# y copies ahead of the mix parts at chunk ends, two sums of a second attention a slot later, and the 1/sum tables on ScalarE

**Trace summary.** One profiled execution on the slowest core, in us unless ns is written; L12 is line 12 of the kernel. 1 busy time (PEld: TensorE's weight loads), 2 busy tenths in 40 slices (PEclk: granted clock), 3 DMA queues, 4 the chain that ended last, 5 costly groups with the idle time before them and its releaser, 6 DMA issues.

```text
span 1576.5 us, 24844 instructions
## 1 busy us (share of the span) xinstructions
PE 1556.8 (99%) x9330; PEld 1436.2 (91%) x9330; DVE 1116.2 (71%) x1968; ACT 708.5 (45%) x1412; POOL 176.6 (11%) x193
## 2 busy tenths in 40 slices
PE   9999999999999999999999999999999999999999
PEld 6899999999999999999988888888888889999999
DVE  4555668877898778887855587557765685667666
ACT  4665567455675557655622243224421252233223
POOL 2654331000100001014300000000000000000000
PEclk9999999999999999999999999999999999999999
DMA  8343323332544335257566666766666667877866
GB/s 270 115 128 114 81 86 104 120 119 86 176 138 146 119 101 175 85 207 252 203 238 213 235 201 188 240 229 223 184 232 224 214 206 252 301 269 245 292 204 221
DMA packets 132518, 293.15 MB, mean 186 GB/s; under 512 B 13472, under 2 KB 41136, under 8 KB 132400
## 3 DMA queue, kind: packets, MB, share of 16 engines
q1 hardware_dynamic: 120560, 249.08, 49.9%
q0 software_dynamic: 11840, 42.48, 7.0%
HBM read 239.61 MB, written 51.90 MB: 185 GB/s over the span
## 4 chain that ended last, share of the span: by engine, by line
PE 87%; DVE 10%; ACT 1%; issue 1%; DMA 1%; POOL 0%; DVEq 0%; ACTq 0%; POOLq 0%
PE acc L1026 11%; PE side L813 9%; PE h L813 9%; PE side L814 9%; PE side L815 9%; PE h L815 9%; PE h L814 9%; PE acc L1030 6%; PE acc L813 5%; PE acc L815 5%; PE acc L814 5%; DVE piece L1466 2%; DVE mixed L1466 2%; DVE floats L1684 1%; DVE g L1466 1%
## 5 line engine op out<-in xcount | busy, mean ns | idle before, releaser
L1026 PE MATMUL acc<-g,w 128*128 128x288 f32 x1792 | 272.3, 294 | 0.0
L1026 PEld LDWEIGHTS acc<-g,w 128*128 128x128 f32 x1792 | 249.0, 188 | 0.0
L813 PE MATMUL h<-attn,mixed 128*128 128x288 f32 x512 | 157.8, 308 | 6.6 <-DVE g L1466 3.6
L1164 ACT ACTIVATE g<-floats 128x288 fp32r<-128x288 f32 x192 | 85.3, 444 | 171.2 <-DVE floats L1684 119.6
L1352 ACT ACTIVATE rows_b<-side 128x512 f32<-128x512 f32 (+1 forms) x60 | 33.4, 556 | 285.6 <-PE side L815 285.6
L1030 PE MATMUL acc<-g,w 128*128 128x288 f32 x896 | 156.3, 296 | 0.4 <-DVE g L1466 0.4
L815 PE MATMUL h<-attn,mixed 128*128 128x288 f32 x512 | 151.0, 295 | 0.0
L814 PE MATMUL h<-attn,mixed 128*128 128x288 f32 x512 | 150.9, 295 | 0.0
L1030 PEld LDWEIGHTS acc<-g,w 128*128 128x128 f32 x896 | 131.2, 188 | 0.8 <-DVE g L1466 0.8
L1164 ACT ACTIVATE piece<-floats 128x512 fp32r<-128x512 f32 (+3 forms) x217 | 128.6, 616 | 4.8 <-PE side L815 2.9
L1466 DVE TENSOR_TENSOR g<-floats,g 128x288 fp32r<-128x288 f32 x192 | 87.4, 455 | 50.5 <-ACT g L1164 49.1
(11 more groups left out here) (292 smaller groups left out, 3934.1 us busy)
## 6 DMA issues: line engine op xcount, KB each, us to landing
ring<-w_scratch SPq DMA_DIRECT2D x90, 512.0 KB, 4.4
wring<-d_scratch SPq DMA_DIRECT2D x168, 256.0 KB, 3.0
ring_c<-w_scratch SPq DMA_DIRECT2D x60, 512.0 KB, 4.0
w_scratch<-piece POOLq DMA_DIRECT2D x36, 512.0 KB, 3.8
floats<-w_in SPq DMA_DIRECT2D x64, 256.0 KB, 3.1
ring_b<-w_scratch SPq DMA_DIRECT2D x30, 512.0 KB, 5.1
d_scratch<-piece POOLq DMA_DIRECT2D x42, 256.0 KB, 3.7
ring<-d_scratch SPq DMA_DIRECT2D x42, 256.0 KB, 2.9
```

The costliest lines, as they stand in the source:

```text
L813: pe.matmul(dst, w[0], x[0], start=start, stop=False, **kw)
L1026: pe.matmul(acc[:, m, 0:CH], w2[:, j, x, m * P:(m + 1) * P], g[:, s % 2, 0, :], start=False, stop=False)
L1164: return nc.scalar.activation(dst, src, ACT.Copy, **kw)
```

**Timings so far.**

| | before |
|---|---|
| median of 3 runs | 1577.51 us |
| range of the runs | 1576.84 to 1579.14 us |
| profiled execution, its own time | 1578.34 us |
| its span | 1576.5 us |
| TensorE (PE) busy | 1556.8 us, 99% |
| VectorE (DVE) busy | 1116.2 us, 71% |
| ScalarE (ACT) busy | 708.5 us, 45% |
| GpSimd (POOL) busy | 176.6 us, 11% |
| TensorE in the chain that ended last | 87% |
| VectorE in the chain | 10% |

**Reference program.**

```python
def sm_attn(qq, kk, vv):
    s = scale * np.matmul(qq, kk.transpose(0, 1, 3, 2))
    s = s - np.max(s, axis=-1, keepdims=True)
    a = np.exp(s)
    a = a / (np.sum(a, axis=-1, keepdims=True) + 1e-09)
    return np.matmul(a, vv)
p_packed = sm_attn(p, k, v)            # first attention
out = sm_attn(q, p_packed, p_packed)   # second attention
x = out.transpose(0, 2, 1, 3).reshape(B * S, H * D)
h = x @ w_in                           # 512 -> 2048
x = (np.maximum(h, 0.0) + alpha * np.minimum(h, 0.0)) @ w_out
g = x @ w_gate                         # 512 -> 1536
y = (g * (1.0 / (1.0 + np.exp(-g))) * (x @ w_val)) @ w_down
```

**Modification.** Three things. In the last slot of a chunk, the slot's y products and the copies of y come ahead of OUT in the list, where OUT came first (it holds work in slots 63, 127 and 191). For the two second attentions that have `norm=9`, batch 1 and batch 2 with c = 1, the sum of the exponentials with its reciprocal is in the slot behind that of the exponentials, no longer in the same one. And the table of 1/sum by heads of the first attention, two VectorE operations a batch in the slots of the reciprocals, is made by two ScalarE copies with a scale, some slots later; the reciprocals of the next batch wait for it.

```diff
@@ _first_attention
     s = at + turn
+    MID[s].append(("table", b))
     for t in range(ST):
@@ _second_attention
     MID[at + 2].append(("exp2", b, c))
-    BACK[at + 2].append(("sum2", b, c))
+    BACK[at + (2 if norm == 3 else 3)].append(("sum2", b, c))
     BACK[at + norm].append(("norm2", b, c))
@@ PLAN
-    PLAN += OUT[_s]
     if _s % NT1 < NT1 - 1:
-        PLAN += BACK[_s] + [("y", _s)]
+        PLAN += OUT[_s] + BACK[_s] + [("y", _s)]
     else:
-        PLAN += [("y", _s), ("ycopy", _s // NT1)] + BACK[_s]
+        PLAN += [("y", _s), ("ycopy", _s // NT1)] + OUT[_s] + BACK[_s]
@@ ScalarE
+            def table(b):
+
+                once.wait_ge(rec_ready, 2 * b)
+                if b == 1:
+                    once.wait_ge(sp_done, 2)
+                else:
+                    once.wait_ge(spread_done, b - 1)
+                for half in range(2):
+                    ins = copy(row_recs[:, half, :], row_heads[:, b % 2, :], scale=rec1[:, half:half + 1])
+                ins.then_inc(spread_ready, 1)
+
@@ VectorE, rec1_
                 once.wait_ge(exp1_done, n + 1)
+                once.wait_ge(spread_ready, b - 1)
                 nc.vector.tensor_scalar(eps1[:, h], sum1[:, h], EPS, None, ALU.add).then_inc(den1_step, 1)
                 once.wait_ge(den1_step, n + 1)
                 nc.vector.reciprocal(rec1[:, h], eps1[:, h]).then_inc(rec_ready, 1)
-                once.wait_ge(rec_ready, n + 1)
-                nc.vector.tensor_scalar(row_recs[:, half, :], row_heads[:, b % 2, :], rec1[:, h], None, ALU.mult
-                                        ).then_inc(spread_ready, 1)
@@ VectorE, spread
-                once.wait_ge(spread_ready, 2 * b)
+                once.wait_ge(spread_ready, b)
```

More of the change, by code:

```diff
@@ L1419, in _ @@
                     exp2(e)
+                elif e[0] == "table":
+                    table(e[1])
                 elif e[0] == "mixAout":
```

**After the run.** About level: a run takes 0.41% less time than it did.

| | before | after |
|---|---|---|
| median | 1579.16 us, 8 runs | 1573.03 us, 8 runs |
| range | 1576.84 to 1584.92 us | 1571.40 to 1574.56 us |
| span of the profiled execution | 1576.5 us | 1570.0 us |
| TensorE busy | 1556.8 us | 1555.7 us |
| ratio of the times | | 0.9959, 95% interval 0.9945 to 0.9973 |

The kernel became 0.41% faster, 6.5 us by the ratio. The interval in microseconds is 4.3 to 8.7 us.

What follows compares the result with a forecast made beforehand. TensorE, busy 1556.8 of 1576.5 us, was taken as the bound, so only its idle time could be gained: 1.6 + 1.5 + 0.2 = 3.3 us, less 0.3, gives 3.0 us and 1574.5 us, range 1571.8 to 1577.8.

Steps and rivals of the forecast that it cites:

- the chunk ends: Three chunk ends: copies of y put ahead of the mix parts take back 1.6 of TensorE's 2.2 us of waits.
- 0.3 us given back: Slot behind a chunk end: g now stands behind the mix parts on both engines, a loss of 0.3 us.
- slot 33: TensorE's longest wait for g, 1.7 us: sum and EPS addition moved a slot on fall into VectorE's slack, 1.5 us gained.
- within 0.2%: Whole kernel: time within 0.2% of before, chance 0.47; faster by over 0.2% had 0.44, slower 0.09.
- the third term: Tables off VectorE: 0.2 us gained at the 0.9 us wait of the turned probabilities for VectorE's transposes; queue elsewhere mostly not late.
- The other moved sum: The moved sum other than slot 33's: it ends no wait of TensorE, so it gives nothing.
- The way to the other side: Mix parts delay g in three slots, ScalarE's tables in seven, 0.5 us each: 5 us against 3.3 gained, 1579.3 us.

**Why the prediction was right on the side and too small by half.**

It forecast 3.0 us faster, 1574.5 us, from three terms: 1.6 us at the chunk ends less 0.3 us given back, 1.5 us in slot 33, and 0.2 us for the tables. Measured were 6.5 us, 0.41% (interval 0.27% to 0.55%). It gave "within 0.2%" a little more chance (0.47) than the gain of over 0.2% that came (0.44). That the measured 1573.03 us still lies near the 1574.5 us is in part luck: the forecast started from a median of 1577.51 us of three runs, and over eight runs the kernel before took 1579.16 us. From 1577.51 us the measured ratio would give 1571.0 us.

**The main cause.** VectorE made g (a slot's activation, which TensorE multiplies next) late for TensorE at a few places, and more than half of what that cost was not VectorE's own work. A TENSOR_SCALAR operation on 4 or 18 columns, 0.2 us of work, begun while GpSimd was subtracting, stood until GpSimd ended: 1.00 and 0.91 us for the table in slots 6 and 9, 1.10 us for the addition of EPS in slot 33, 1.23 us for that in slot 46. The change takes the table off VectorE (with the table gone, the addition of slot 46 begins ahead of GpSimd) and moves the addition of slot 33 to a place where it takes 0.18 us. The start of each of TensorE's 9330 matmuls was compared with that of the same matmul before: TensorE gained 1.70 us behind slots 6 and 9, 1.98 us behind slot 33 (0.2 us of it given back a slot later) and 0.34 us at slot 49. Of the 3.7 us in the first two, 2.4 us are the time by which the three operations were held up (0.77, 0.68 and 0.92 us). The other part of the gain, 2.19 us at three chunk ends, comes from the order alone. That being held up, and not the length of VectorE's queue, made the waits behind slots 6 and 9 was shown by putting a reciprocal of the same 0.23 us in the table's place in the queue: 1.50 of the first 1.70 us stayed gained, and the 0.2 us lost are about its length. The time of that kernel, 1578.42 us against 1579.48 us (ratio 0.9996, interval 0.9984 to 1.0007), is too coarse to show it, and at slots 33 and 49, where its length put the additions behind GpSimd's start again, it gained nothing. The Trainium skill, "SBUF — State Buffer", section "Who interferes with whom", names the mechanism: VectorE and GpSimd share a pair of SBUF ports, `tensor_scalar` can use that pair in its two-port modes, and whichever of the two "issues first gets the shared pair for the whole instruction". The traces here agree: in each of those four cases VectorE's operation ended 0.03 to 0.04 us after GpSimd's did, and one that began 0.16 us ahead of GpSimd took 0.18 us. They show who waits and until when, not the port.

**The step that failed: the third term, the tables, 0.2 us.** It took the table at its length in slot 33 (0.32 us) and found the queue "mostly not late" elsewhere. Inside the change the table gave 2.0 us: with only the table put back on VectorE the kernel took 1575.72 us against the 1573.03 us of the full change, and the starts of the matmuls lost just 1.70 us at slots 6 and 9 and 0.34 us at slot 49. Alone, on the kernel before, it made the kernel 3.6 us faster (ratio 0.9977, interval 0.9968 to 0.9987). The place named for this term was right, the 0.9 us wait at slot 49, which shrank by 0.3 us; its two largest places were missed. The waits were in the list from the start: TensorE waited for g four times, 3.6 us in all, and the prediction used only the longest, 1.7 us. Two of the others, 1.2 us, stand behind tables of 0.91 and 1.00 us. The operation's own summary had the hint as well, in the kernel before (duration ns, min/median/max):

```profile
L1519 DVE TENSOR_SCALAR floats<-floats x14: 228/229/999, 61.1 to 572.1; 128x4 f32<-128x4 f32 x14
```

The same work on the same shape takes 229 ns at the median and 999 ns at worst. That is a strong hint that something else holds it; the engine that was busy just then says what.

**Slot 33, 1.5 us forecast, 1.98 us measured, 1.8 us net.** The mechanism held in the main, that the sum falls into slack one slot on, though 0.2 us came back there; but the forecast charged the addition's 1.11 us as VectorE's work. As it was a collision with GpSimd, it also goes when the table in front of it goes: with only the table on ScalarE 1.27 us was gained there without moving the sum. The two parts don't add up in this slot, 1.27 and 1.98 us alone giving 1.98 us together.

**The chunk ends, 1.3 us net forecast, 2.19 us measured.** The prediction counted 1.6 of the 2.2 us of TensorE's waits for the copies of y as gained. TensorE does not wait for the copies at all any more, so the 0.6 us kept back for them were not needed. The 0.3 us given back behind the chunk ends came out larger, 0.3 to 0.4 us at two of them. With the order alone changed the starts gave 2.20 us there; that kernel took 1577.64 us against 1579.31 us (ratio 0.9991, interval 0.9982 to 1.0001).

**The other moved sum, forecast at nothing,** gave nothing: at slot 49 the start of the matmuls moved by 0.01 us with the two sums alone.

**The way to the other side,** ScalarE late by its tables and by the mix parts, 5 us, did not come. (By its own terms it adds up to 1579.2 us, not 1579.3.) The mix parts, now behind the copies, cost 0.3 to 0.4 us at two chunk ends. ScalarE's tables are 14 copies, and this is their group in the profile after (busy us, mean ns of one, idle time before them):

```profile
L1164 ACT ACTIVATE floats<-floats 128x4 f32<-128x4 f32 x14 | 3.3, 290 | 0.0
```

They are 3.3 us of work over the whole kernel. With the tables on ScalarE and nothing else changed, TensorE lost no more than 0.1 us against the kernel before anywhere ahead of slot 148.

**What stays open.** Around slot 148 ScalarE's split waits for a store of a piece to land, and TensorE waits behind it. The store took 6.68 us before and 6.32 us after the change, but 7.93 us with only the order changed (a row of the chain of waits: start us, us, what):

```profile
488.17 7.93 DMA w_scratch<-piece
```

It took 8.50 us with only the two sums moved, and there the matmuls lost 2.73 us, 1.1 us of it in longer waits and most of the rest at half clock. In the five of the eight traces with a store under 6.7 us, TensorE's waits in that stretch were 1.6 to 2.0 us in all, and in the three others 3.0 to 3.1 us. Each of these is one execution. Whether a store is long there because the kernel reaches slot 148 at another moment, or by chance, was not settled. It may be part of why moving the sums alone and changing the order alone, worth 1.8 and 2.2 us at their places, measured 1.3 and 1.4 us in time; the intervals of both (about 1.5 us to either side) hold the larger values too.

**What to carry to other kernels.**

Compare the median and the maximum of each small operation on VectorE; where one takes four times its median somewhere, look for what holds it up, for what it costs is then not its length. Where GpSimd works beside VectorE, move a small TENSOR_SCALAR that stands ahead of the critical product to ScalarE, or start it before GpSimd's next operation; splitting it into smaller pieces bought nothing. Add up every wait of the kind, not the longest, and do not add the gains of two edits that end the same wait.

**What the runs showed of the hardware.**

- A TENSOR_SCALAR on 3, 4, 9 or 18 fp32 columns, with input and output in SBUF, is held up by a GpSimd subtraction of 1.3 us in whose first 0.4 us it begins (0.91 to 1.27 us in place of 0.17 to 0.23 us); one on a single column (0.09 to 0.15 us) and a reciprocal on 1, 11 or 18 columns (0.16, 0.23 and 0.27 us) are not. In the eight traces 25 operations of the first kind began inside a subtraction that had 0.25 us or more to go, and each ended 0.03 us behind it; the eleven that began with under 0.12 us to go took their usual 0.16 to 0.18 us. The Trainium skill, "VectorE: DVE Perf Modes", section "Mode 2×_2P — use both read ports for one tensor", lets that mode in when the outermost dimension longer than one is even, or odd and the same in source and destination; the 3 and 9 columns, odd and the same, agree with it.
- Who starts first decides, at a scale of 0.1 us: the addition of EPS took 0.18 us when it began 0.16 us ahead of GpSimd, all but done by then, and 1.24 us when it began 0.06 us behind.
- Two-input operations are slower at some of these places too: the product with 1/sum, 0.75 us at the median, took up to 1.68 us in the kernel before, at 227.24 us, with a GpSimd subtraction from 227.01 to 228.30 us.
- TensorE's granted clock fell to 0.50 (1.2 GHz) for some 3 us around slot 150 in two of eight traces, after stretches of 2 us in which it was busy for 0.79 and 1.11 us. With 1.08, 0.88, 0.43 and 0.42 us busy in such a stretch, in four other kernels, it stayed at 1.00.
